# Decayed attention in two half tiles of 64 tokens on 64x64 array tiles, with r and k loaded as columns and the key rows turned from them, ahead of a routed and a dense feed-forward layer

### What does this kernel compute?

```python
def _attn_ref(r, k, v, w, u):
    for t in range(S):
        kt, vt, rt = (k[:, :, t], v[:, :, t], r[:, :, t])
        cur = np.einsum('bhd,bhe->bhde', u[None] * kt, vt)
        y[:, :, t] = np.einsum('bhd,bhde->bhe', rt, state + cur)
        state = w[None, :, :, None] * state + np.einsum('bhd,bhe->bhde', kt, vt)

def reference(...):
    x = attn_out.transpose(0, 2, 1, 3).reshape(B * S, H * D)
    x = _moe_ref(x, ...)          # rows with x @ w_skip > 0 go through one of 8 experts (384 -> 1024 -> 384)
    return _moe2_ref(x, w_in, w_out)   # 384 -> 2048 -> 384 with h * tanh(softplus(h))
```

### Which lines change?

The inputs are laid out on the host ahead of the kernel: r and k as columns (head dimension on the partitions, two heads in one group of 128, 16 empty partitions each), v as rows of a tile, the last layer's weights in 24 pieces. On the chip, one VectorE operation decays the columns of r and k of a tile. Scores need no transposing; only the decayed keys are turned, and ScalarE copies them out for the key-value products. A tile is treated as two halves of 64 tokens: scores and their products with v are taken within a half, and the second half reads the state after the first (`half_state`). The decay table has 64 powers and is built by doubling on the columns. The bonus is a matmul of r*k with the columns of u, and GpSimd multiplies it by v. The tiles of the four batches are interleaved, the loop is unrolled, loads have rings of three and four buffers, and the decay is made two tiles ahead. The stages behind attention are unchanged. The code of the new functions (the old ones are above):

```diff
+        HALF = P // 2
+        POW = HALF.bit_length() - 1
+        RKS, KVS, WS, DECS, XS = 3, 4, 3, 3, 3
+        PIECE = ffn_pieces.shape[2] // 2
+        ORDER = [(b, c) for c in range(NC) for b in range(B)]
+        LAST = NT - 1
...
+            def load_rk(j):
+                n = j % RKS
+                if j < RKS:
+                    sp.dma_start(rk_in[:, n].rearrange("p a q t -> p (a q t)"), rk_cols[row(j)]).then_inc(rk_loaded[n], 16)
+                    return
+                sp.wait_ge(dec_ready, j - RKS + 1)
+                sp.wait_ge(prod_ready, j - RKS + 1)
+                for g in range(2):
+                    rows = slice(g * SLOT, g * SLOT + D)
+                    sp.dma_start(rk_in[rows, n].rearrange("p a q t -> p (a q t)"),
+                                 rk_cols[row(j), rows]).then_inc(rk_loaded[n], 16)
+            def load_kv(j):
+                n = j % KVS
+                if j >= KVS:
+                    sp.wait_ge(v_bonus_ready, j - KVS + 1)
+                    sp.wait_ge(y_done, 2 * (j - KVS + 1))
+                sp.dma_start(v_in[:, n], v_rows[row(j)]).then_inc(kv_loaded[n], 16)
+            def load_w(j):
+                n = j % WS
+                if j >= WS:
+                    sp.wait_ge(lo_in_ready, j - WS + 1)
+                    sp.wait_ge(lo_out_ready, j - WS + 1)
+                sp.dma_start(w_stage[:, n].rearrange("p a n -> p (a n)"), ffn_pieces[j]).then_inc(w_loaded[n], 16)
...
+            def product(j):
+                n = j % RKS
+                pool.wait_ge(rk_loaded[n], rk_load_done(j))
+                if j >= 2:
+                    pool.wait_ge(turned, j - 1)
+                nc.gpsimd.tensor_tensor(prod[:, j % 2], rk_in[:, n, 0], rk_in[:, n, 1], ALU.mult).then_inc(prod_ready, 1)
+            def bonus_rows(j):
+                pool.wait_ge(xb_ready, j + 1)
+                pool.wait_ge(kv_loaded[j % KVS], kv_load_done(j))
+                if j >= 2:
+                    pool.wait_ge(x_ready, j - 1)
+                nc.gpsimd.tensor_tensor(v_bonus[:, j % 2].rearrange("p (h d) -> p h d", h=H),
+                                        v_in[:, j % KVS].rearrange("p (h d) -> p h d", h=H),
+                                        xb[:, j % XS, DM:DM + H].unsqueeze(2).to_broadcast([P, H, D]),
+                                        ALU.mult).then_inc(v_bonus_ready, 1)
+            def low_out(j):
+                pool.wait_ge(hi_ready, j + 1)
+                nc.gpsimd.tensor_tensor(w_in_piece(wout_lo, j), w_stage[:, j % WS, 1], w_in_piece(wout_hi, j).bitcast(F32),
+                                        ALU.subtract).then_inc(lo_out_ready, 1)
+            product(0)
+            product(1)
+            for j in range(NT):
+                bonus_rows(j)
+                if j + 2 < NT:
+                    product(j + 2)
+                if j >= 1:
+                    low_out(j - 1)
+            low_out(LAST)
...
+            R, K = pow_rk[:, 0], pow_rk[:, 1]
+            def times(n, count):
+                return w_pow[:, n, :].unsqueeze(2).to_broadcast([P, PAIRS, count])
+            step(nc.vector.memset(R[:, :, HALF:HALF + 1], 1.0))
+            step(nc.vector.memset(K[:, :, HALF - 1:HALF], 1.0))
+            u_zero = step(nc.vector.memset(u_pair[:], 0.0))
+            for a in range(2):
+                nc.vector.memset(ps_kv[:, a, 0:DM], 0.0).then_inc(kv_zeroed, 1)
+            dve.wait_ge(w_col_loaded, 16)
+            grown = step(nc.vector.tensor_scalar(w_pow[:, 0, :], w_col[:], 1 / SAFE_DECAY, SAFE_DECAY, ALU.min, ALU.max))
+            for n in range(POW):
+                size = 1 << n
+                after(grown)
+                square = step(nc.vector.tensor_tensor(w_pow[:, n + 1, :], w_pow[:, n, :], w_pow[:, n, :], ALU.mult))
+                step(nc.vector.tensor_tensor(R[:, :, HALF + size:HALF + 2 * size], R[:, :, HALF:HALF + size],
+                                             times(n, size), ALU.mult))
+                grown = step(nc.vector.tensor_tensor(K[:, :, HALF - 2 * size:HALF - size], K[:, :, HALF - size:HALF],
+                                                     times(n, size), ALU.mult))
+            after(square)
+            inverse = step(nc.vector.reciprocal(w_inv[:], w_pow[:, POW, :]))
+            after(inverse)
+            inv = w_inv[:].unsqueeze(2).to_broadcast([P, PAIRS, HALF])
+            nc.vector.tensor_tensor(K[:, :, HALF:P], K[:, :, 0:HALF], inv, ALU.mult).then_inc(pow_ready, 1)
+            nc.vector.tensor_tensor(R[:, :, 0:HALF], R[:, :, HALF:P], inv, ALU.mult).then_inc(pow_ready, 1)
+            tile_decay = step(nc.vector.tensor_tensor(w_pow[:, POW + 1, :], w_pow[:, POW, :], w_pow[:, POW, :], ALU.mult))
+            def decayed(j):
+                n = j % RKS
+                dve.wait_ge(rk_loaded[n], rk_load_done(j))
+                nc.vector.tensor_tensor(dec[:, j % DECS], rk_in[:, n], pow_rk[:], ALU.mult).then_inc(dec_ready, 1)
+            def result(j):
+                dve.wait_ge(y_done, 2 * (j + 1))
+                dve.wait_ge(v_bonus_ready, j + 1)
+                if j >= XS:
+                    dve.wait_ge(x_stored[j % XS], store_done(j - XS))
+                    dve.wait_ge(turned, j - XS + 3)
+                nc.vector.tensor_tensor(x_out[:, j % XS], ps_y[:, 0:DM], v_bonus[:, j % 2],
+                                        ALU.add).then_inc(x_ready, 1)
+            def masked(j):
+                shape = [P, 2, PAIRS, HALF]
+                dve.wait_ge(att_done, 4 * (j + 1))
+                nc.vector.tensor_tensor(att[:, j % 2], ps_att[:, :, 0:PAIRS * HALF].rearrange("p g (q t) -> p g q t", q=PAIRS),
+                                        mask[:].unsqueeze(1).unsqueeze(1).to_broadcast(shape), ALU.mult).then_inc(att_ready, 1)
+            def half_way(j):
+                b, c = ORDER[j]
+                dve.wait_ge(kv_done, 4 * (j + 1))
+                if c == 0:
+                    nc.vector.tensor_copy(half_state[:, j % 2], ps_kv[:, 0, 0:DM]).then_inc(half_ready, 1)
+                else:
+                    dve.wait_ge(state_ready, j - B + 1)
+                    nc.vector.tensor_tensor(half_state[:, j % 2], ps_kv[:, 0, 0:DM], state[:, b, c % 2],
+                                            ALU.add).then_inc(half_ready, 1)
+            def summed(j):
+                dve.wait_ge(half_ready, j + 1)
+                if j >= 1:
+                    dve.wait_ge(state_ready, j)
+                nc.vector.tensor_tensor(state_sum[:], ps_kv[:, 1, 0:DM], half_state[:, j % 2], ALU.add).then_inc(sum_ready, 1)
+            def carried(j):
+                b, c = ORDER[j]
+                dve.wait_ge(sum_ready, j + 1)
+                nc.vector.tensor_tensor(state[:, b, (c + 1) % 2].rearrange("p (q e) -> p q e", q=PAIRS),
+                                        state_sum[:].rearrange("p (q e) -> p q e", q=PAIRS),
+                                        times(POW + 1, 2 * D), ALU.mult).then_inc(state_ready, 1)
+            def low_in(j):
+                dve.wait_ge(hi_ready, j + 1)
+                nc.vector.tensor_tensor(w_in_piece(win_lo, j), w_stage[:, j % WS, 0], w_in_piece(win_hi, j).bitcast(F32),
+                                        ALU.subtract).then_inc(lo_in_ready, 1)
+            dve.wait_ge(pow_ready, 2)
+            decayed(0)
+            after(u_zero)
+            dve.wait_ge(u_loaded, 16)
+                nc.vector.tensor_copy(u_pair[rows, :, g], u_col[rows, :]).then_inc(u_ready, 1)
+            dve.wait_ge(consts, 5)
+            for a in range(2):
+                half = slice(a * HALF, (a + 1) * HALF)
+                nc.vector.tensor_copy(mask[half, :], causal[half, half]).then_inc(mask_ready, 1)
+            decayed(1)
+            after(tile_decay)
+            dve.wait_ge(mask_ready, 2)
+            for j in range(NT):
+                if j >= 1:
+                    result(j - 1)
+                masked(j)
+                half_way(j)
+                if j + 2 < NT:
+                    decayed(j + 2)
+                if ORDER[j][1] + 1 < NC:
+                    summed(j)
+                if j >= 1:
+                    low_in(j - 1)
+                if ORDER[j][1] + 1 < NC:
+                    carried(j)
...
+            def high(j):
+                act.wait_ge(w_loaded[j % WS], w_load_done(j))
+                nc.scalar.activation(w_in_piece(win_hi, j), w_stage[:, j % WS, 0], ACT.Copy)
+                nc.scalar.activation(w_in_piece(wout_hi, j), w_stage[:, j % WS, 1], ACT.Copy).then_inc(hi_ready, 1)
+            def store(j):
+                act.wait_ge(x_ready, j + 1)
+                act.dma_start(x_rows[row(j) * P:(row(j) + 1) * P, :], x_out[:, j % XS]).then_inc(x_stored[j % XS], 16)
+            def turned_out(j):
+                lo = 0 if j >= 1 else DM
+                hi = DM + H if j + 1 < NT else DM
+                act.wait_ge(turned, j + 2)
+                if j >= 2:
+                    act.wait_ge(v_bonus_ready, j - 1)
```

(264 more changed lines are left out.)

339 lines of the change are left out of this document (48 added, 291 removed).

### What did one profiled run look like?

The page is one execution under the profiler, slowest core; times in us unless marked ns, Lnnn a source line. Parts: engine busy times, 40 slices in busy tenths (PEclk is TensorE's granted clock), DMA queues, the critical chain, the costliest instruction groups (busy, mean ns, idle before and its releaser), DMA issues.

```text
span 846.0 us, 13805 instructions
## 1 busy us (share of the span) xinstructions
PE 744.3 (88%) x5036; PEld 688.8 (81%) x5036; DVE 562.6 (66%) x616; ACT 412.8 (49%) x473; POOL 140.5 (17%) x162
## 2 busy tenths in 40 slices
PE   1988887888339999997679999999999999999997
PEld 0887887878229999997568998899888899889986
DVE  7667667676665676665166677756776677766776
ACT  3222232222114555544167676667756667566770
POOL 4445445354111212222000000000000000000000
PEclk9989999999658999999798999999999999999999
DMA  6365465562045656755200101101101000100101
GB/s 128 71 142 135 115 139 123 135 137 71 19 168 190 244 205 208 245 191 185 75 1 1 38 0 38 38 0 37 37 0 37 2 35 0 37 0 1 38 0 38
DMA packets 117881, 69.89 MB, mean 83 GB/s; under 512 B 91113, under 2 KB 112890, under 8 KB 117856
## 3 DMA queue, kind: packets, MB, share of 16 engines
q1 hardware_dynamic: 110736, 58.40, 24.8%
q0 software_dynamic: 2304, 6.23, 2.1%
q10 hardware_dynamic: 4816, 4.93, 1.7%
HBM read 57.82 MB, written 12.58 MB: 83 GB/s over the span
## 4 chain that ended last, share of the span: by engine, by line
PE 45%; DVE 4%; ACT 2%; issue 1%; ACTq 0%; DVEq 0%
PE ps_h L1333 7%; PE ps_h L1331 7%; PE ps_h L1332 7%; PE ps_res L1347 7%; PE ps_res L1348 7%; PE ps_res L1349 7%; PE ps_h L1322 1%; ACT h L1405 1%; DVE n L1459 1%; DVE n L1457 1%; DVE g_lo L1463 1%; ACT e L1409 0%; DVE g_hi L1461 0%; DVE e L1470 0%; DVE n L1474 0%
## 5 line engine op out<-in xcount | busy, mean ns | idle before, releaser
L1347 PE MATMUL ps_res<-wout_hi,g_hi 128*128 128x384 f32 x352 | 120.9, 344 | 4.2 <-DVE g_lo L1449 4.2
L1348 PE MATMUL ps_res<-wout_lo,g_hi 128*128 128x384 f32 x352 | 120.4, 342 | 0.0
L1349 PE MATMUL ps_res<-wout_hi,g_lo 128*128 128x384 f32 x352 | 120.2, 342 | 0.0
L1405 ACT ACTIVATE h<-ps_h 128x512 f32<-128x512 f32 x96 | 56.7, 599 | 129.2 <-PE ps_h L1333 107.7
L1331 PE MATMUL ps_h<-x_hi,win_hi 128*128 128x512 f32 x288 | 114.2, 396 | 1.9 <-DVE x_lo L1435 1.4
L1333 PE MATMUL ps_h<-x_hi,win_lo 128*128 128x512 f32 x288 | 114.2, 397 | 0.0
L1332 PE MATMUL ps_h<-x_lo,win_hi 128*128 128x512 f32 x288 | 114.0, 396 | 0.0
L1470 DVE TENSOR_SCALAR e<-h 128x2048 f32<-128x2048 f32 x24 | 29.5, 1228 | 85.2 <-ACT h L1405 85.2
L1474 DVE SCALAR_TENSOR_TENSOR n<-e 128x2048 f32<-128x2048 f32 x24 | 55.0, 2293 | 45.6 <-ACT e L1409 45.6
L1347 PEld LDWEIGHTS ps_res<-wout_hi,g_hi 128*128 128x128 f32 x352 | 67.0, 190 | 5.3 <-DVE g_lo L1449 4.6
L1348 PEld LDWEIGHTS ps_res<-wout_lo,g_hi 128*128 128x128 f32 x352 | 67.1, 191 | 0.7
(11 more groups left out here) (187 smaller groups left out, 1657.7 us busy)
## 6 DMA issues: line engine op xcount, KB each, us to landing
w_in<-in_moe_w SPq DMA_DIRECT2D x18, 1536.0 KB, 6.8
r_in<-in_r SPq DMA_DIRECT2D x24, 192.0 KB, 2.8
k_in<-in_k SPq DMA_DIRECT2D x24, 192.0 KB, 3.3
v_in<-in_v SPq DMA_DIRECT2D x24, 192.0 KB, 3.8
x_rows<-x_out ACTq DMA_DIRECT2D x24, 192.0 KB, 2.4
x<-x_rows SPq DMA_DIRECT2D x6, 768.0 KB, 4.5
out_rows<-res SPq DMA_DIRECT2D x24, 192.0 KB, 1.9
w_stage<-in_moe_w_in SPq DMA_DIRECT2D x24, 128.0 KB, 3.0
```

The lines of the kernel that those rows point to most:

```text
L1347: nc.tensor.matmul(dst, g_hi[:, q % 2, f, toks], wout_hi[:, at, :], start=lead, stop=False)
L1348: nc.tensor.matmul(dst, g_hi[:, q % 2, f, toks], wout_lo[:, at, :], start=False, stop=False)
L1349: mm = nc.tensor.matmul(dst, g_lo[:, q % 2, f, toks], wout_hi[:, at, :], start=False, stop=end)
L1405: nc.scalar.activation(h2[:, q % 2, f, :], ps_h2[f][:], ACT.Copy).then_inc(h2_ready[f], 1)
```

### How long did it take before?

| | |
|---|---|
| median of 3 runs | 847.74 us (847.14 to 849.38) |
| profiled execution, its own time | 847.8 us |
| its span | 846.0 us |
| mean granted TensorE clock | 0.951 of full speed |
| TensorE busy | 744.3 us (88%) |
| VectorE busy | 562.6 us (66%) |
| ScalarE busy | 412.8 us (49%) |
| GpSimd busy | 140.5 us (17%) |

### What did the forecast say?

It took attention to be bound by one loop through TensorE and VectorE; 24 tiles of 6.7 us, with start and end, 13 + 161 + 3 = 177 instead of 217.6, gave 808 us, range 788 to 832.

### Did it help?

The edit saved 6.6% of the run time.

The changed kernel takes 792.89 us (median of 4 runs, 788.28 to 796.02), the kernel before 847.91 us (847.14 to 849.38): 55.0 us less, ratio 0.9345 (95% interval 0.9289 to 0.9401). The profiled execution took 790.37 us at a span of 788.6 us. Attention's last gate matmul ends at 159.3 us instead of 217.6; behind it everything takes 629.3 us instead of 628.4. So all of the gain lies in attention and its start.

A forecast was written before the change was run, and what follows sets the result against it.

The forecast's parts named there:

- the prediction's sum: Attention block: 24 x 6.7 = 161 us, ending near 13 + 161 + 3 = 177 instead of 217.6, about 40 us less.
- The loop: Attention before: output add, both decays on VectorE, turning waiting 1.08 us, then TensorE without a break; period 7.65 us.
- TensorE's work in a tile: Attention tile after the change: estimates for scores, key-values, output rows, bonus, state, key turning, gate and chunk total 6.7 us.
- The cost by array area: Attention's small matmuls: time goes by array area used, giving scores 0.9, key-values 0.9, bonus 0.95, gate 0.7 us.
- About 5 us, below TensorE: Attention tile after the change: VectorE needs about 5 us, below TensorE's 6.7.
- The other side: Attention: small tiles do not overlap or the array drops to half clock; 9 us a tile, about 860 us; slower 0.05.

### Why was the prediction right, and where it was off?

The prediction said 808 us, 40 us less; measured were 792.9 us against 847.9. Way and range were right, the size was a quarter short, and the gain did not come where the prediction's sum had it.

**The main cause.** TensorE has less to do in a tile, above all because small matmuls in different quarters of its array (64 rows by 64 columns each) work side by side. From the first scores to the last gate matmuls attention takes 148.6 us instead of 194.5. TensorE is busy 134.9 us of it instead of 169.3, though the granted clock was 0.89 instead of 0.93, and stands 13.7 us instead of 25.1: three quarters of the 45.8 us are less work, one quarter less waiting. With the same instructions issued quarter by quarter, and nothing else changed, TensorE is busy 186 us, a full-clock tile takes 7.14 us instead of 5.18, and the kernel takes 832.8 us; so 40 of the 55 us hang on the alternation. The rest of the gain is the earlier start, first scores at 10.65 instead of 23.14 us, 12.5 us by the traces.

**The order of the work.** It is a second way to most of the same gain, not a share on top of it. In the kernel before, the decays of the next tile lay between a tile's output add and the transposes, and TensorE stood 25.2 us in all for them. With nothing changed in that kernel but the decays made two tiles ahead, and six load buffers, filled earlier, it took 809.7 us, 38.1 us less, and attention 156.9 us instead of 194.5. But with the decay put back into the loop of the changed kernel, the time was 793.3 us, no different from 792.9. On top of the small tiles the two tiles of lead gave nothing that these runs can tell; on top of the lead, the rest of the change gave 17 us, the start among it.

**The loop.** The prediction's picture of the kernel before was right: output add, decays, a wait of 1.08 us, then TensorE to the end. Its sum lets a tile fall from 8.1 us to TensorE's work alone, which it put at 6.7 us after 6.6 before. By that sum the whole gain in a tile is the wait and the stretches at half clock, and for the full clock it gave no reason. In the old kernel with the decays ahead just this was measured: 1.65 us a tile (47.8 against 37.9 us for six), at a granted clock of 0.99 instead of 0.93. In the changed kernel it was not so: the clock fell to 0.89, and the work fell instead.

**The loads.** The prediction did not see that the decays can move ahead only with the loads. With three buffers VectorE waited 42.4 us for them, and the old kernel became 7.4 us slower. The change brings both.

**TensorE's work in a tile.** The estimate was 6.7 us. This is the step that was mis-sized: at full clock the last tiles take 4.83 us. From group to group the scores take 0.5 instead of 0.9, the key-values 0.6 instead of 0.9, the bonus 0.5 instead of 0.95, the gate 0.45 instead of 0.7. The cost by array area was too dear. With all small matmuls issued quarter by quarter a tile took 7.14 us; so without alternation the small tiles would be slower than the old whole ones (6.3 us). The Trainium skill, TensorEngine Tiling (Array Packing), section Key Properties, states that different tiles can load weights and multiply in parallel; this trace agrees, by a factor of about 2, where four quarters fully side by side would give 4.

**Luck in the number.** With 4.83 us in place of 6.7 the prediction's own sum would have been 13 + 116 + 3 = 132 us for the end of the block, and about 762 us for the kernel, below its range. What brought the time back into the range are terms that the sum put at nothing: the tile of 5.18 us that VectorE sets, TensorE's other waits, and the lower clock.

**VectorE.** "About 5 us, below TensorE" was right in size, but the order of the two came out the other way: at full clock VectorE works without a break for 5.18 us. Of this, 1.08 us is its state update held back by GpSimd's product (1.62 instead of 0.54 us). With the product nearly left out the update took 0.55 us and the kernel 785.1 us; its runs, 780.9 to 792.3 us, overlap those of the changed kernel, 788.3 to 796.0, so the hold is shown, and its worth in the kernel's time only roughly. The Trainium skill, GPSIMD Engine Reference, section Key points, says that GpSimd shares its interfaces to the buffer with VectorE, and names contention with VectorE instructions that have two inputs there; the trace agrees: the output add, which reads one input from the accumulators, stays at 0.55 us beside a GpSimd operation that has both inputs in the buffer.

**What was given back.** 23 tiles at 5.18 us would be 119 us; they took 139.2. The eight tiles in which the granted clock was below 1.00 lie 15.1 us above that, two of them 8.35 us long and wholly at half clock; in one TensorE also stood 2.1 us. Most of the rest is a tile of 7.33 us, in which TensorE stood 2.3 us. So the tiles' gain at full clock, over 1 us each against the old kernel with its decays ahead, was in good part lost to the clock. With the decay put back into the loop, a full-clock tile took 5.87 us and the kernel still 793.3.

**The other side.** The prediction's rival was a block at half clock, 9 us a tile, 860 us. It did not come, but it lay close: with the two halves of the chunk issued one after the other, and nothing else changed, all of attention ran at the lower level, 9.67 us a tile, and the kernel took 874.0 us. A chance of 0.05 for it was small.

**Open.** What decides when the clock rises was not found. Pauses do not explain it: the kernel with only the chunk in turn never paused and stayed at the lower level; with all groups in turn TensorE paused no more, and reached the full level between 41 and 51 us. Nor was it tried what the array tiles, the columns with their fewer transposes, the bonus on TensorE and the new start bring each alone; the 12.5 us of the start are read from the traces, not from a run.

### What carries over to other kernels?

Issue small matmuls so that neighbours use different quarters of the array: here the same instructions quarter by quarter cost 40 us. Look, too, for the work of the next tile that stands in this tile's loop, and move it ahead together with its loads and their buffers: in the old kernel that alone gave 38 us, and without the loads it cost 7. Do not add up such gains before both are measured together, since two changes can remove the same time. And where an engine runs at two clocks, take a kernel's time per tile at each of them, because one change of order can move it from one to the other.

### What did the runs show of the hardware?

- Nearly the same program, with the chunk matmuls alone in another order, ran attention at the lower clock from end to end, with TensorE busy 210.0 of 210.0 us. The Trainium skill, TensorE: Matmul & The Clock Gate, section What's actually happening, has activity release the throttle; in this run unbroken work of small matmuls did not.
- The granted clock printed as 1.00 in that stretch, while four transposes took 1.12 us instead of 0.66. The same holds in the first 35 us of the kernel before (1.11 us). The durations are to be read beside the clock.
- Two neighbours in different quarters cost about half of two in the same: 32 instructions of the scores about 0.5 us against 1.1.
- A VectorE operation with both inputs in the buffer, begun 0.25 us behind a GpSimd operation, ended 0.43 us behind it: 1.63 us instead of 0.54. With one input in the accumulators it took 0.55 us beside GpSimd's work.
